# Weighing the values of the first three query tiles in another form: values stationary, four heads at a time, division after the product

### What is the reference?

```python
scores = scale * np.matmul(q, k.transpose(0, 1, 3, 2))
keep = (pos[None, :] < n_sink) | ((rel >= 0) & (rel < window))      # n_sink 4, window 128
scores = np.where(keep, scores, -1e9)
a = np.exp(scores - max(scores)); a = a / (sum(a) + 1e-09)
x = np.matmul(a, v)                       # then (batch, position) by (head, dim): 1536 x 512
h = np.maximum(x @ w_in, 0.0); x = h * h @ w_out
h = x @ w_in2
g = (a0 + a1*h + a2*h**2 + a3*h**3) / (1 + |b0|*|h| + |b1|*h**2 + 1e-6)
out = g @ w_out2
```

### Which lines change?

The first three query tiles take the form that the later ones have. `weigh` is removed; `weigh_heads` weighs their units too, in slots 6, 10, 14, ... 26, four heads at once, with the values stationary (64 columns a head, even heads in the lower half of the output's partitions and odd heads in the upper half). The turned probabilities of such a tile lie in a buffer of raw weights that has not been loaded yet, 2 x 128 columns a unit, and no longer in the ring of four units. `finish` and `tile_out` are removed: the inverse sums of a tile are made on VectorE in its slot "0 later", spread on ScalarE ("1 later"), turned on TensorE and copied by ScalarE ("2 later"), multiplied with the output on VectorE ("3 later"), and split ("4 later" on ScalarE, "5 later" on VectorE). For these three tiles the product lies in `sq`.

```diff
@@ -221,6 +221,18 @@
         def turned_at(u):
             return u % GROUP * 2 * P
+        def turned_unit(u):
+
+            cols = P * turned_tiles(u)
+            if u < UNITS:
+                room = weights_raw[FT - 1 - u // H][:, :, :].rearrange("p c n -> p (c n)")
+                return room[:, u % H * 2 * P:u % H * 2 * P + cols]
+            return bpT[:, turned_at(u):turned_at(u) + cols]
+
+        def product_home(qt):
+
+            return sq[:, :, :].rearrange("p c n -> p (c n)")[:, 0:DM] if qt < QT else inv_cols[:, :]
+
         def turned_pair(p):
@@ -277,12 +289,12 @@
         def o_bank(qt):
             return y_ps[:, 3, :] if qt in (0, 2) else o_ps[:, :]
-        def slots_before(qt):
-
-            return H * qt + H + 4
-
-        def done_at(s):
-            return [qt for qt in range(QT) if slots_before(qt) == s]
+        def inv_bank(qt):
+            return y_ps[:, 2, :] if qt < QT else s_ps[:, 0, :]
+
+        def ended(s, later):
+
+            return s >= H and s % H == later
         def steps(blk):
...
@@ -870,11 +881,13 @@
                 def pT_part(u):
                     act.wait_ge(u_turned, u + 1)
-                    if u >= GROUP:
-                        act.wait_ge(u_pv, u - GROUP + 1 if u < LEAD - 2 else u // GROUP * GROUP)
-                    cols = turned_cols(u)
-                    nc.scalar.activation(bpT[:, turned_at(u):turned_at(u) + cols], turn_bank(u)[:, 0:cols], ACT.Copy
-                                         ).then_inc(pT_by_act, 1)
+                    if u >= UNITS + GROUP:
+                        act.wait_ge(u_pv, u // GROUP * GROUP)
+                    cols = P * turned_tiles(u)
+                    ins = nc.scalar.activation(turned_unit(u), turn_bank(u)[:, 0:cols], ACT.Copy)
+                    if with_sinks(u):
+                        ins = nc.scalar.activation(turned_sinks(u), turn_bank(u)[:, 2 * P:3 * P], ACT.Copy)
+                    ins.then_inc(pT_by_act, 1)
                 def copy_turned(p):
@@ -930,28 +943,29 @@
                     exp(s)
                     if ends_sinks(s):
                         pack_sinks(s // GROUP)
-
-                def tile_out(qt):
-                    act.wait_ge(x_turned, qt + 1)
-                    nc.scalar.activation(xT[:, 0, HI, :, qt * P:(qt + 1) * P],
-                                         y_ps[:, 2, :].rearrange("p (c n) -> p c n", c=KC), ACT.Copy
-                                         ).then_inc(tile_high, 1)
+                    if ended(s, 1):
+                        spread(s // H - 1)
+                    if ended(s, 2):
+                        inv_copy(s // H - 1)
+                    if ended(s, 4):
+                        x_high(s // H - 1)
                 def spread(qt):
                     act.wait_ge(inv_made, qt + 1)
-                    if qt == QT:
-                        act.wait_ge(x_turned, QT)
-                    else:
-                        act.wait_ge(inv_turned, qt - QT)
+                    if qt:
+                        act.wait_ge(inv_turned, qt)
                     nc.scalar.activation(o_sb[:, :].rearrange("p (h d) -> p h d", h=H),
                                          row_inv[:, :].rearrange("p (h o) -> p h o", o=1).to_broadcast([P, H, D]),
                                          ACT.Copy).then_inc(inv_spread, 1)
                 def inv_copy(qt):
-                    act.wait_ge(inv_turned, qt - QT + 1)
-                    act.wait_ge(tile_ready, qt)
-                    nc.scalar.activation(inv_cols[:, :], s_ps[:, 0, :], ACT.Copy).then_inc(inv_copied, 1)
+                    act.wait_ge(inv_turned, qt + 1)
+                    if qt:
+                        act.wait_ge(tile_ready, qt)
+                    else:
+                        act.wait_ge(masks_made, 4)
+                    nc.scalar.activation(product_home(qt), inv_bank(qt), ACT.Copy).then_inc(inv_copied, 1)
                 def x_high(qt):
                     blk, j = divmod(qt, QT)
@@ -961,9 +975,9 @@
                         act.wait_ge(o_read, qt + 1)
                     else:
                         act.wait_ge(u_pv, H * (qt + 1))
-                    of = inv_cols if qt < DIVIDED else o_ps
+                    of = product_home(qt) if qt < DIVIDED else o_ps[:, :]
                     nc.scalar.activation(xT[:, blk % 2, HI, :, j * P:(j + 1) * P],
-                                         of[:, :].rearrange("p (c n) -> p c n", c=KC), ACT.Copy
+                                         of.rearrange("p (c n) -> p c n", c=KC), ACT.Copy
                                          ).then_inc(tile_high, 1)
                 def split_high(k):
...
@@ -1268,60 +1280,44 @@
                     nc.vector.reciprocal(pair_inv[:, m:m + 2], pair_den[:, m:m + 2]).then_inc(pair_inv_made, 1)
                 def pT_part(u):
-                    cols = turned_cols(u)
+                    cols = P * turned_tiles(u)
                     dve.wait_ge(u_turned, u + 1)
-                    if u >= GROUP:
-                        dve.wait_ge(u_pv, u - GROUP + 1 if u < LEAD - 2 else u // GROUP * GROUP)
-                    nc.vector.tensor_copy(bpT[:, turned_at(u):turned_at(u) + cols], turn_bank(u)[:, 0:cols]
-                                          ).then_inc(pT_by_dve, 1)
+                    if u >= UNITS + GROUP:
+                        dve.wait_ge(u_pv, u // GROUP * GROUP)
+                    nc.vector.tensor_copy(turned_unit(u), turn_bank(u)[:, 0:cols]).then_inc(pT_by_dve, 1)
                 def sums(qt):
                     dve.wait_ge(u_exp, H * (qt + 1))
-                    if qt > QT:
-                        dve.wait_ge(inv_spread, qt - QT)
+                    if qt:
+                        dve.wait_ge(inv_spread, qt)
                     nc.vector.tensor_scalar(row_den[:, :], row_sum[:, qt % 2, :], 1e-9, None, ALU.add
                                             ).then_inc(den_made, 1)
                     dve.wait_ge(den_made, qt + 1)
                     nc.vector.reciprocal(row_inv[:, :], row_den[:, :]).then_inc(inv_made, 1)
-                def finish(qt):
-
-                    sums(qt)
-                    dve.wait_ge(inv_made, qt + 1)
-                    dve.wait_ge(u_pv, H * (qt + 1))
-                    if qt:
-                        dve.wait_ge(x_turned, qt)
-                    nc.vector.tensor_tensor(
-                        o_sb[:, :].rearrange("p (h d) -> p h d", h=H),
-                        o_bank(qt).rearrange("p (h d) -> p h d", h=H),
-                        row_inv[:, :].rearrange("p (h o) -> p h o", o=1).to_broadcast([P, H, D]), ALU.mult
-                    ).then_inc(o_read, 1)
-
                 def slot(s):
                     scores(s)
                     if s >= 2 and s % 2 == 0:
                         pT_part(s - 2)
-                    if s % H == 2 and s > H:
-                        finish(s // H - 1)
-
-                def tile_out(qt):
-                    dve.wait_ge(tile_high, qt + 1)
-                    nc.vector.tensor_tensor(xT[:, 0, LO, :, qt * P:(qt + 1) * P],
-                                            y_ps[:, 2, :].rearrange("p (c n) -> p c n", c=KC),
-                                            xT[:, 0, HI, :, qt * P:(qt + 1) * P].bitcast(F32), ALU.subtract
-                                            ).then_inc(tile_ready, 1)
+                    if ended(s, 0):
+                        sums(s // H - 1)
+                    if ended(s, 3):
+                        divide(s // H - 1)
+                    if ended(s, 5):
+                        x_low(s // H - 1)
                 def divide(qt):
-                    dve.wait_ge(inv_copied, qt - QT + 1)
+                    dve.wait_ge(inv_copied, qt + 1)
                     dve.wait_ge(u_pv, H * (qt + 1))
-                    nc.vector.tensor_tensor(inv_cols[:, :], o_ps[:, :], inv_cols[:, :], ALU.mult).then_inc(o_read, 1)
+                    home = product_home(qt)
+                    nc.vector.tensor_tensor(home, o_bank(qt), home, ALU.mult).then_inc(o_read, 1)
                 def x_low(qt):
                     blk, j = divmod(qt, QT)
                     dve.wait_ge(tile_high, qt + 1)
-                    of = inv_cols if qt < DIVIDED else o_ps
+                    of = product_home(qt) if qt < DIVIDED else o_ps[:, :]
                     nc.vector.tensor_tensor(xT[:, blk % 2, LO, :, j * P:(j + 1) * P],
-                                            of[:, :].rearrange("p (c n) -> p c n", c=KC),
+                                            of.rearrange("p (c n) -> p c n", c=KC),
                                             xT[:, blk % 2, HI, :, j * P:(j + 1) * P].bitcast(F32), ALU.subtract
                                             ).then_inc(tile_ready, 1)
...
@@ -1630,28 +1624,6 @@
                                                   ident[:, :])
                     ins.then_inc(u_turned, 1)
-                def weigh(u):
-                    qt, m, i = unit(u)
```

(71 more changed lines are left out.)

### What did one profiled run look like?

How to read it: one execution, slowest core, us unless ns; L and a number is a source line. 1 busy time by engine, 2 the same in 40 slices (tenths; PEclk the granted TensorE clock), 3 DMA queues, 4 the chain that set the end, 5 groups by cost and what they waited for, 6 DMA issues and landing times.

```text
span 630.3 us, 10366 instructions
## 1 busy us (share of the span) xinstructions
PE 622.3 (99%) x3706; PEld 585.6 (93%) x3706; DVE 444.3 (70%) x703; ACT 375.8 (60%) x853; POOL 357.7 (57%) x441
## 2 busy tenths in 40 slices
PE   8999999999999999999999999999999999999996
PEld 6889999999999999999999999998999999999995
DVE  5645656355555656433577789989999799988995
ACT  4755765365444545433222576777877777778874
POOL 6999866022333334330222479887777677767773
PEclk9999999999999999999999999999999999999999
DMA  7776211052021401000444210021002100001001
GB/s 254 247 258 226 99 43 43 1 164 84 1 85 44 142 26 59 18 2 4 130 134 131 76 62 2 0 101 51 1 1 76 58 18 0 1 2 50 1 0 56
DMA packets 28972, 43.36 MB, mean 69 GB/s; under 512 B 4080, under 2 KB 19440, under 8 KB 28400
## 3 DMA queue, kind: packets, MB, share of 16 engines
q1 hardware_dynamic: 28912, 42.61, 20.5%
HBM read 36.31 MB, written 6.29 MB: 68 GB/s over the span
## 4 chain that ended last, share of the span: by engine, by line
PE 96%; ACT 1%; DMA 1%; issue 0%; SPq 0%; DVE 0%; POOL 0%; ACTq 0%; DVEq 0%
PE h_ps L1545 27%; PE y_ps L1868 21%; PE y_ps L1557 21%; PE s_ps L1545 11%; PE o_ps L1545 5%; PE o_ps L1675 3%; PE s_ps L1602 2%; PE s_ps L1624 2%; PE s_ps L1598 1%; PE y_ps L1598 1%; PE o_ps L1685 1%; PE y_ps L1645 1%; DMA q_pair<-in_q_pack 1%; PE o_ps L1645 1%; PE y_ps L1624 0%
## 5 line engine op out<-in xcount | busy, mean ns | idle before, releaser
L1545 PE MATMUL h_ps<-xT,weights 128*128 128x384 f32 x960 | 190.2, 340 | 0.4 <-DVE sq L1237 0.3
L1545 PEld LDWEIGHTS h_ps<-xT,weights 128*128 128x128 f32 x960 | 167.4, 188 | 3.7 <-issue 2.5
L1557 PE MATMUL y_ps<-hid,weights 128*128 128x384 f32 x768 | 149.7, 338 | 0.0
L1868 PE MATMUL y_ps<-weights,hid 128*128 128x512 f32 x576 | 141.8, 392 | 0.0
L1557 PEld LDWEIGHTS y_ps<-hid,weights 128*128 128x128 f32 x768 | 132.8, 188 | 0.5 <-issue 0.5
L1868 PEld LDWEIGHTS y_ps<-weights,hid 128*128 128x128 f32 x576 | 107.2, 188 | 19.3 <-POOL hid L777 0.3
L869 ACT ACTIVATE sq<-sq 128x384 f32<-128x384 f32 x64 | 33.4, 522 | 105.2 <-DVE sq L1237 105.2
L777 POOL TENSOR_TENSOR hid<-p_buf,hid 128x384 fp32r<-128x384 f32 x63 | 64.1, 1018 | 47.0 <-ACT hid L1098 46.9
L1196 DVE TENSOR_TENSOR hid<-sq,hid 128x384 fp32r<-128x384 f32 x64 | 46.9, 733 | 60.1 <-ACT hid L827 60.1
L1227 DVE RECIPROCAL s_ps<-q_buf 128x384 f32<-128x384 f32 x32 | 82.0, 2561 | 3.3
L768 POOL TENSOR_TENSOR q_buf<-h_abs,q_buf 128x384 f32<-128x384 f32 x64 | 65.6, 1024 | 18.1 <-ACT q_buf L845 14.7
(11 more groups left out here) (148 smaller groups left out, 874.2 us busy)
## 6 DMA issues: line engine op xcount, KB each, us to landing
weights_raw<-in_w_pack SPq DMA_DIRECT2D x32, 512.0 KB, 4.5
bk_raw<-in_k_pack SPq DMA_DIRECT2D x24, 256.0 KB, 3.6
q_pair<-in_q_pack SPq DMA_DIRECT2D x21, 256.0 KB, 3.5
bv<-in_v_pack SPq DMA_DIRECT2D x24, 128.0 KB, 2.7
y_scratch<-xT SPq DMA_DIRECT2D x2, 1536.0 KB, 6.0
xT<-y_scratch SPq DMA_DIRECT2D x2, 1536.0 KB, 6.8
out_y<-out_stage SPq DMA_DIRECT2D x3, 768.0 KB, 3.6
inv_cols<-in_q_pack SPq DMA_DIRECT2D x3, 256.0 KB, 4.3
```

The lines of the kernel that those rows point to most:

```text
L1545: ins = nc.tensor.matmul(bank, weights[:, i, wp, W_IN, t * P:(t + 1) * P], x, start=(t == 0 and n == 0), stop=(t == KC - 1 and n == 2))
L1557: ins = nc.tensor.matmul(y_ps[:, m, 0:NT], weights[:, i, wp, W_OUT, m * P:(m + 1) * P], hid[:, i % 2, gp, :], start=(i == 0 and n == 0), s ...
L1868: ins = nc.tensor.matmul(y_bank(turn, t), hid2[:, i % RING, gp, t * P:(t + 1) * P], weights[:, i, wp, W_OUT, :], start=(i == 0 and n == 0) ...
```

### How fast was the old version?

| what | value |
|---|---|
| time, median of 3 | 632.4 us |
| span of the profiled execution | 630.3 us |
| PE busy | 622.3 us (99%), 3706 matmuls |
| VectorE busy | 444.3 us (70%) |
| ScalarE busy | 375.8 us (60%) |
| GpSimd busy | 357.7 us (57%) |
| chain that ended last | PE 96%, ACT 1%, DMA 1% |

### Faster or slower?

The edit cost 1.0% of the run time.

The changed kernel takes 638.4 us (median of 4 runs, 637.89 to 640.75) beside 632.5 us for the kernel before on the same chip (4 runs, 632.14 to 633.00). The ratio on record, over all these runs, is 1.0101, interval 1.0089 to 1.0113; by the medians it is 5.9 us slower. In the profiles the span goes from 630.3 to 636.5 us.

A forecast was written before the change was run, and what follows sets the result against it. The prediction took TensorE, busy 622.3 of 630.3 us, to bound the kernel. Cheaper weighing (2.1 + 0.3 us) less 1.0 us for waits gave 1.4 us gained: 631.0 us forecast, range 629.5 to 632.8 us.

The forecast's parts named there:

- cheaper weighing: TensorE, first three query tiles: stationary values save 2.1 us for 16 heads of two key tiles, 0.3 us in the first tile.
- allowance of 1.0 us: TensorE between weighing bursts: 1.0 us subtracted for waits while scores, exponentials and copies follow each other with two slots' slack.
- The turned inverse sums replace the turned outputs, four transposes for four: TensorE, first three query tiles: inverse sums are transposed instead of outputs, the same count, so 0 us.
- The strongest way to the other side: Early tiles: in-order ScalarE paces slots between bursts, TensorE waits outweigh the saving; about 633.8 us; slower by over 0.2%: 0.13.
- a balance of ScalarE's busy time (5.76 of 8 us): ScalarE, early tiles: two added operations give 7.6 us of work in about 8.1 us per tile, fitting tightly.
- its 99%: TensorE, whole kernel: busy 622.3 of 630.3 us, so taken to set the end.
- any advance pass through to the rest: After the early tiles: split queries ready at 44.53 us, taken at 46.83 us, so 2.3 us of advance pass through.

### Why was the prediction wrong?

Forecast were 631.0 us, 1.4 us less than before, as the sum of a cheaper weighing (2.1 and 0.3 us) and an allowance of 1.0 us for waits; measured were 638.4 us, 5.9 us more than before. The main cause of the 5.9 us: TensorE, in order, waits in three places for the spread inverse sums, 0.95, 1.96 and 1.53 us by the profile, and behind the longest wait its granted clock is 0.50 until about 30 us, which costs some 1.6 us more (an estimate from the granted clocks). With these transposes fed from a constant, so that they wait for nothing (this leaves out the division in these tiles), and all other work kept, the kernel took 632.5 us instead of 638.4.

- **"The turned inverse sums replace the turned outputs, four transposes for four", counted at 0 us.** This step failed. The count of work was right, its place was not. Before, a tile's output was turned on TensorE five slots after the tile's last unit was scored, behind the work of the slot two after the one in which VectorE divided it, and TensorE shows no wait for it. After, the chain of row sum, reciprocal, spreading and turning has to end two slots earlier; two slots also last less now, about 1.4 us without weighing where they lasted 2.3 us; the spreading stands on ScalarE behind the exponentials of the next head, and the weighing that could fill the time stands behind the turning. With weighing and turning swapped on TensorE, no work changed, the kernel took 633.6 us, 1.5 us more than the kernel before where the change as made took 5.9 us more.
- **The strongest way to the other side, "ScalarE sets the pace of every slot", 633.8 us.** This named neither the place nor the size. Two copies more per tile on ScalarE, added to the kernel before, gave 632.3 us (0.2 us more), and four heads a burst in the old form gave 632.7 us (0.7 us more). Added up they make 0.9 of the 5.9 us. The loss sat at three points, which a balance of ScalarE's busy time (5.76 of 8 us) cannot show.
- **The cheaper weighing, 2.1 us and 0.3 us.** The form is as cheap as the later tiles said (1.09 us for four heads, and 1.02 us to the start of the next instruction, which is how the 0.40 us of the old form were read), but little of it came through. In the best version (weighing ahead of turning, the first two tiles turned one slot later, no addition of 1e-9; 631.5 us) the first layer begins 0.4 us and the kernel ends 0.6 us sooner than before. Four slots of the third tile, one turning included, took 4.68 us there (22.84 to 27.52 us) and 4.93 us before (23.17 to 28.10 us): 0.25 us less, not the 0.52 us of four times 0.13. TensorE was not as bound as its 99% said: before, weight loads were busy 25.3 of the 30 us from 8 to 38 us, and in the best version 21.2 us, at almost the same end. What left the slots came back in part as waits for exponentials, 0.9 us before, 2.2 us with four heads a burst in the old form, and 3.0 us in the kernel without the waits for the sums. The allowance of 1.0 us was too small. Of 2.4 us, 0.4 us arrived at the first layer; how the other 2.0 us are split was not isolated.
- **An operation of 128x8 elements in the new chain.** It was counted at nothing. It took 1.02 and 0.68 us in the second and third tile, each time while GpSimd ran a longer operation that had begun before it. Without it the kernel took 635.0 us, 2.8 us more than the kernel before. Before the change the same operation took 0.39, 0.26 and 0.16 us in the three tiles, and TensorE waited for nothing that followed from it.
- **The end.** I let any advance pass through to the rest. That held where it was made: turned one slot later, the three waits were gone, but the last tile's low parts held the first layer for 1.08 us, and the kernel took 632.6 us; with the last tile a slot earlier 631.5 us.

### What carries over to other kernels?

When an operation is replaced by another of the same size, look at its slot in each engine's order: what has to be done by then, on which queue that stands, and what lies between. On an engine that runs in order, put the work that is ready (here the weighing) ahead of the work that waits for a chain over two other engines, and look at the granted clock behind an idle stretch on TensorE: here one of 1.96 us cost about 1.6 us more than its length. A busy share of 99% does not prove that cheaper work moves the end; here the weight loads, 84% busy in the stretch, showed the room. Last, work that is moved later has its own reader: the turning moved one slot later cleared three waits and made one of 1.08 us at the first layer.

### What did the runs show of the hardware?

- **VectorE held by GpSimd.** An addition of a constant over 128x8 elements, from SBUF to SBUF, took 0.16 us when alone, but 1.02 us when it began 0.05 us behind a GpSimd operation of 1.04 us. The reciprocal of the same elements was not held: in the kernel without the addition it took 0.19 us in the third tile, where it began 0.39 us into a GpSimd operation of 1.05 us (in the second tile it began 0.02 us ahead of one, which proves nothing). The Trainium skill, "SBUF — State Buffer", section "Who interferes with whom", says that the two engines share a pair of ports under an exclusive lock, which VectorE wants for such an addition in a two-port mode and not for an instruction with one SBUF input outside those modes; the traces agree for the addition. It does not say to which kind the reciprocal belongs; by the trace it was not held.

GpSimd and VectorE in order of time, kernel without the addition:

```profile
32.17 1.05 POOL L643 TENSOR_SCALAR weights<-weights_raw 128x1024 fp32r<-128x1024 f32 x1
...
32.56 0.19 DVE L1293 RECIPROCAL row_inv<-row_sum 128x8 f32<-128x8 f32 x1
```

- **Two inputs from SBUF.** Splitting the low parts of a tile took 0.69 us in all three tiles before, with one input in an accumulation bank; with the product in SBUF, so that both inputs lie there, it took 0.69 to 0.87 us in the changed kernel and 1.00 to 1.24 us in the one turned a slot later. The same section of the Trainium skill, "SBUF — State Buffer", "Who interferes with whom", says that an instruction with two SBUF inputs contends with GpSimd's reads; the traces agree.

VectorE in order of time, kernel turned one slot later:

```profile
27.77 1.24 DVE L1319 TENSOR_TENSOR xT<-sq,xT 128x512 fp32r<-128x512 f32 x1 [0.51 <-ACT xT L979]
```

- **The clock.** In the changed kernel TensorE was busy 1.29 of the 2 us from 22 to 24 us and 0.75 of the 2 us from 24 to 26 us, around the wait of 1.96 us; the granted clock was 0.67 from 26 to 28 us, 0.50 (1.2 of 2.4 GHz) from 28 to 30 us and 0.96 from 30 to 31 us. The wait of 1.53 us in the same kernel (busy 1.87 of the 2 us from 34 to 36 us, 0.60 of the 2 us from 36 to 38 us) left it at 1.00 until 44 us. With waits of 0.36 and 0.91 us (weighing ahead of turning) the mean clock of the span was 0.999, in the changed kernel 0.996.
